# ELU's negative part and the rounding of g moved to ScalarE in a fused attention and two-layer MLP kernel

## The edit

Two output weight blocks and those after them are rounded some steps later. In the last steps, one output tile of step 93 is computed after the seventh block of step 95. In layer 2, ScalarE computes max(0, 1 - Exp(h)) by Relu after the Exp and also rounds g into `g_hi`; VectorE's minimum-and-add and maximum become one instruction, max(-T, h). The last step (95) keeps its old form.

```diff
 W2_STEPS = {ALL - UNITS + _v: _blocks for _v, _blocks in (
-    (1, [(IN, 0)]), (3, [(IN, 1), (IN, 2), (OUT, 0)]), (5, [(IN, 3), (IN, 4), (OUT, 1), (OUT, 2)]),
-    (8, [(IN, 5), (OUT, 3)]), (9, [(OUT, 4)]), (10, [(IN, 6)]), (11, [(IN, 7)]), (12, [(OUT, 5), (OUT, 6)]),
-    (14, [(OUT, 7)]))}
+    (1, [(IN, 0)]), (3, [(IN, 1), (IN, 2), (OUT, 0)]), (5, [(IN, 3), (IN, 4), (OUT, 1)]), (8, [(IN, 5), (OUT, 2)]),
+    (9, [(OUT, 3)]), (10, [(IN, 6)]), (11, [(IN, 7)]), (12, [(OUT, 4), (OUT, 5)]), (14, [(OUT, 6)]), (15, [(OUT, 7)]))}
...
 (fast_step, TensorE)
-                second_product(V - LAG)
+                for o in range(KT if V < 2 * ALL - 1 else KT - 1):
+                    second_tile(V - LAG, o)
...
             seventh_block(2 * ALL - 1)
-            second_tile(2 * ALL - 2, 0)
+            second_tile(2 * ALL - 1 - LAG, KT - 1)
             fourth_block(2 * ALL - 1)
             rows_of_2(2 * ALL - 1, 0).then_inc(h_done, 1)
-            second_tile(2 * ALL - 2, 1)
-            second_tile(2 * ALL - 2, 2)
+            second_product(2 * ALL - 2)
             last_tiles()
...
 (exponential, ScalarE)
-                act.activation(T[V % 2], h_bank(V)[:, 0:2, :], ACT.Exp).then_inc(e_done, 1)
+                act.activation(T[V % 2], h_bank(V)[:, 0:2, :], ACT.Exp).then_inc(e_raw, 1)
+                act.wait_ge(e_raw, fast(V) + 1)
+                act.activation(T[V % 2], T[V % 2], ACT.Relu, scale=-1.0, bias=one[:, :]).then_inc(e_done, 1)
+
+            def round_g(V):
+                act.wait_ge(g_done, V + 1)
+                act.wait_ge(y_unit, V - 1)
+                act.activation(g_hi[V % 2][:, :, :], T[V % 2], ACT.Copy).then_inc(g_hi_done, 1)
...
 (step V of layer 2, ScalarE)
                     exponential(V - 1)
                     keep_prefix(V, 2)
-                    if V == 2 * ALL - 1:
-                        last_exponential(1)
                     if unit == UNITS - 1:
                         drain_tile(group, 0)
                         drain_tile(group, 1)
+                    round_g(V - 1)
+                    if V == 2 * ALL - 1:
+                        last_exponential(1)
...
 (split_g, VectorE)
-                dve.tensor_copy(g_hi[i][:, :, :], T[i]).then_inc(g_hi_done, 1)
+                if V < ALL:
+                    dve.tensor_copy(g_hi[i][:, :, :], T[i]).then_inc(g_hi_done, 1)
...
 (elu, VectorE)
-                dve.tensor_scalar(T[i], T[i], 1.0, -1.0, ALU.min, ALU.add).then_inc(elu_step, 1)
-                dve.wait_ge(elu_step, V - ALL + 1)
-                dve.tensor_tensor(T[i], h_bank(V)[:, 0:2, :], T[i], ALU.max).then_inc(g_done, 1)
+                dve.scalar_tensor_tensor(T[i], T[i], -1.0, h_bank(V)[:, 0:2, :], ALU.mult, ALU.max).then_inc(g_done, 1)
```

More of the change, by code:

```diff
@@ L124, in attention_mlp @@
         w_sums = sb("w_sums", [128, EXTRA, 128])[:, :, :]
+        one = sb("one", [128, 1])
         T = [mid[:, i * 1024:(i + 1) * 1024].rearrange("p (t n) -> p t n", t=2) for i in range(2)]
@@ L266, in attention_mlp @@
                                                          sem("atan_done"), sem("sin_done"))
-        e_done, elu_step = sem("e_done"), sem("elu_step")
+        e_raw, e_done, elu_step = sem("e_raw"), sem("e_done"), sem("elu_step")
         g_done, g_hi_done, g_split, y_unit, y_tile, y_free = (sem("g_done"), sem("g_hi_done"), sem("g_split"),
@@ L270, in attention_mlp @@
         x2_hi_done, x2_done = sem("x2_hi_done"), sem("x2_done")
-        last_halves, scores_half = sem("last_halves"), sem("scores_half")
+        last_halves, scores_half, one_set = sem("last_halves"), sem("scores_half"), sem("one_set")
         w_form, w_forms, x_form, x_forms = sem("w_form"), sem("w_forms"), sem("x_form"), sem("x_forms")
@@ L703, in _ @@
             x_forms_of(0)
+            pool.memset(one[:, :], 1.0).then_inc(one_set, 1)
             for n in range(UNITS):
@@ L1298, in _ @@
                     group, unit = divmod(V - LAG, UNITS)
+                    if V == ALL + 1:
+                        act.wait_ge(one_set, 1)
                     keep_prefix(V - 1, 3)
@@ L1533, in last_elu @@
                 dve.tensor_scalar(part, part, 1.0, -1.0, ALU.min, ALU.add).then_inc(elu_step, 1)
-                dve.wait_ge(elu_step, u + 2 - t)
+                dve.wait_ge(elu_step, 2 - t)
                 dve.tensor_tensor(part, h_bank(V)[:, t, :], part, ALU.max).then_inc(g_done, 1)
```

## The computation

```python
def reference(**kwargs):
    ...
    attn_out = _attn_ref(**attn_kwargs)
    x = attn_out.transpose(0, 2, 1, 3).reshape(B * S, H * D)
    x = _moe_ref(x=x, **moe_kwargs)      # h = x @ w_in; g = h * tanh(softplus(h)); g @ w_out
    return _moe2_ref(x=x, **moe2_kwargs)

def _moe2_ref(x, w_in, w_out):
    h = x @ w_in
    g = np.where(h > 0.0, h, 1.0 * (np.exp(np.minimum(h, 0.0)) - 1.0))
    return (g @ w_out).astype(np.float32)
```

## The kernel as it stood

| | |
|---|---|
| time, median of 3 runs | 853.73 us (853.71 to 853.92) |
| the profiled execution's own time; its span | 852.77 us; 851.2 us |
| TensorE matmuls busy | 844.8 us, 99% of the span |
| VectorE, ScalarE busy | 582.4 us (68%), 458.1 us (54%) |
| chain that ended last | TensorE 96%, ScalarE 1%, VectorE 1% |
| granted clock of TensorE | 1.00 of full speed |
| TensorE's waits from 440 us on that the profile names | two for `g_lo`: 0.53 us at 453.2, 0.91 us at 838.6 |
| ScalarE busy, 600 to 700 us | 37.75 of 100 us |

### One profiled run, no edit

One profiled execution on the slowest core, in us unless ns is written; L12 is line 12 of the kernel. 1 busy time (PEld: TensorE's weight loads), 2 busy tenths in 40 slices (PEclk: granted clock), 3 DMA queues, 4 the chain that ended last, 5 costly groups with the idle time before them and its releaser, 6 DMA issues.

```text
span 851.2 us, 15735 instructions
## 1 busy us (share of the span) xinstructions
PE 844.8 (99%) x6681; PEld 718.7 (84%) x6681; DVE 582.4 (68%) x700; ACT 458.1 (54%) x627; POOL 181.6 (21%) x153
## 2 busy tenths in 40 slices
PE   9999999999999999999999999999999999999998
PEld 7888888888888888888888888888888888888886
DVE  8998766655666665544666887677676676676674
ACT  6787665566666656666887552343343343343322
POOL 3753244332324433202321111002001001000000
PEclk9999999999999999999999999999999999999999
DMA  9533431222133122202231301101101101100101
GB/s 325 192 125 110 150 118 58 64 91 63 55 88 124 59 64 90 64 1 47 94 108 60 112 20 38 37 1 38 38 1 38 38 1 38 38 1 1 38 1 37
DMA packets 23096, 56.71 MB, mean 67 GB/s; under 512 B 6128, under 2 KB 8432, under 8 KB 23024
## 3 DMA queue, kind: packets, MB, share of 16 engines
q1 hardware_dynamic: 17856, 44.87, 16.0%
q10 hardware_dynamic: 5168, 10.82, 3.6%
HBM read 44.28 MB, written 9.44 MB: 63 GB/s over the span
## 4 chain that ended last, share of the span: by engine, by line
PE 96%; ACT 1%; DVE 1%; issue 0%; DMA 0%; ACTq 0%; POOL 0%; DVEq 0%; POOLq 0%
PE y_ps L928 44%; PE h_ps L891 22%; PE h_ps L973 11%; PE a_ps L973 11%; PE a_ps L748 2%; PE a_ps L725 1%; PE a_ps L738 1%; PE y_ps L755 1%; PE h_ps L713 1%; PE y_ps L891 1%; PE h_ps L768 0%; DMA w_raw<-in_w_out 0%; DVE g_lo L1485 0%; ACT mid L1269 0%; PE a_ps L780 0%
## 5 line engine op out<-in xcount | busy, mean ns | idle before, releaser
L928 PE MATMUL y_ps<-g_hi,wout_hi 128*128 128x512 f32 x576 | 224.6, 390 | 1.4 <-DVE g_lo L1485 1.4
L928 PE MATMUL y_ps<-g_lo,wout_hi 128*128 128x512 f32 x576 | 224.1, 389 | 0.0
L928 PE MATMUL y_ps<-g_hi,wout_lo 128*128 128x512 f32 x576 | 224.1, 389 | 0.0
L891 PE MATMUL h_ps<-x_split,win_hi 128*128 128x512 f32 (+1 forms) x576 | 177.1, 389 | 0.1
L1492 DVE TENSOR_TENSOR mid<-mid 128x1024 f32<-128x1024 f32 x48 | 59.6, 1241 | 135.7 <-ACT mid L1211 135.7
L1485 DVE TENSOR_TENSOR g_lo<-mid,g_hi 128x1024 fp32r<-128x1024 f32 x95 | 144.2, 1518 | 3.2
L928 PEld LDWEIGHTS y_ps<-g_hi,wout_hi 128*128 128x128 f32 x576 | 108.1, 188 | 25.6 <-DVE g_lo L1485 2.8
L928 PEld LDWEIGHTS y_ps<-g_hi,wout_lo 128*128 128x128 f32 x576 | 108.1, 188 | 22.5
L928 PEld LDWEIGHTS y_ps<-g_lo,wout_hi 128*128 128x128 f32 x576 | 108.1, 188 | 22.4
L891 PEld LDWEIGHTS h_ps<-x_split,win_hi 128*128 128x128 f32 x576 | 105.8, 188 | 22.0 <-DVE x_split L1415 0.2
L1269 ACT ACTIVATE mid<-h_ps,neg_ln 128x1024 f32<-128x1024 f32 x47 | 52.6, 1120 | 122.7 <-PE h_ps L891 122.7
(11 more groups left out here) (189 smaller groups left out, 1311.6 us busy)
## 6 DMA issues: line engine op xcount, KB each, us to landing
att<-in_att SPq DMA_DIRECT2D x20, 584.0 KB, 5.2
att<-in_att SPq DMA_DIRECT2D x20, 512.0 KB, 3.6
w_raw<-in_w_in SPq DMA_DIRECT2D x16, 384.0 KB, 4.6
w_raw<-in_w_out SPq DMA_DIRECT2D x16, 384.0 KB, 4.1
x_dram<-mid ACTq DMA_DIRECT2D x6, 768.0 KB, 3.6
x_raw<-x_dram SPq DMA_DIRECT2D x5, 768.0 KB, 4.4
out<-mid ACTq DMA_DIRECT2D x5, 768.0 KB, 3.8
mid<-in_first_T SPq DMA_DIRECT2D x2, 512.0 KB, 5.4
```

The source lines that it names most:

```text
L891: m = nc.tensor.matmul(ps, a, b_, start=n == 0, stop=n == len(terms) - 1)
L928: m = nc.tensor.matmul(y_ps[:, o, :], a, b_, start=first and j == 0, stop=last and j == 2, skip_group_check=True)
```

## A guess before measuring

TensorE, busy 99% of the span, was taken to bound the kernel, with ScalarE's order deciding its waits. The terms 8.6 + 2.9 - 0.5 = 11.0 us gave 864.7 us, range 859.5 to 868.5.

## On the chip

Change in run time: +1.6%.

The changed kernel takes 868.06 us (median of 4 runs, 866.29 to 870.25); the kernel before takes 853.82 us in the same comparison. The ratio is 1.016, with a 95% interval of 1.0145 to 1.0175: slower by about 14 us.

The account below looks back on a forecast made before the run.

Parts of the forecast that it names:

- The held queue: Layer 2, five steps with x copies: ScalarE's rounding delays fourth prefix copy; TensorE waits 1.7 us each, 8.6 us together.
- The weight steps: Early layer 2, six steps with weight copies behind the rounding: each overruns its slack by 0.2 to 1.0 us, 2.9 together.
- The ordinary steps: Layer 2 steps without x or weight copies: only the fourth prefix copy waits behind the rounding and still fits, no loss.
- The moved weight block and the moved tile: Before layer 2, the block removes a 0.5 us wait; at the end, the tile gains little, about 1 us idle reappears.
- The other side: Layer 2: copies find room after all and both old waits vanish, giving 852.2 us; chance of faster 0.06.

## Review

### Why the prediction was right

The prediction was 864.7 us with a range of 859.5 to 868.5; the measured 868.06 us lies in it, 0.44 us below its upper end, and two of the four executions (868.75 and 870.25 us) lie above it. It said that the rounding of g, now on ScalarE, holds the copies behind it in ScalarE's program, and that TensorE waits for a prefix copy that comes after those.

**The main cause.** ScalarE's rounding of g cannot start before VectorE's maximum ends, and ScalarE works in program order. So in each step of layer 2 its queue is held for about 1.02 us of waiting and 1.06 us of rounding, behind a Relu of 1.15 us. In the five steps that also round a group of x, the x copies are pushed back (in the third of them they start 4.47 us after the Exp and no longer 1.19 us after it); the prefix copy behind them is late, and in each of the five TensorE waits 1.65 us for it by the record. These five steps lose 9.6 of the 13.7 us that layer 2 lost; six steps with weight copies in the same place lose the rest. With the rounding alone put back on VectorE, and the Relu left on ScalarE, the kernel took 852.70 us, and layer 2's stretch went from 388.3 back to 374.6 us, its length before the change. That run shows the cause outright.

**The held queue: mechanism right, size a little small.** The prediction priced the Relu as the Exp, 1.03 us; it takes 1.15 us. It had the x copies pushed by 3.2 us; they moved by 4.47 - 1.19 = 3.28 us. It had 1.7 us for each x step; the fourth block starts 1.81 us late against the Exp. From one x step to the next, eight steps, it was (626.91 - 499.87) / 2 = 63.52 us before, from the Exps of the first and the third such step, and is 711.12 - 645.69 = 65.43 us after, so each one costs 1.91 us, and five cost 9.6 us where 8.6 were predicted. The records name 1.65 us of the 1.91. The rest can be read from the rows of the kernel before, where nothing waits: the group of matmuls ahead of the fourth block is

```profile
631.82 0.52 PE L973 MATMUL h_ps<-x_split,more_late 128*128 128x256 f32 x3
```

and ends at 632.34 by its record, while the fourth block starts at 632.18 already, 0.16 us earlier. The named wait counts only from the record's end, so those 0.16 us are lost besides; and the first two matmuls behind a wait take 0.50 us in place of 0.40 us. Together that is 0.26 us, the whole difference.

**The weight steps.** Predicted: six steps, 0.2 to 1.0 us each, 2.9 us together. The trace has six waits there, of 0.19, 0.60, 0.60, 0.92, 0.19 and 0.19 us, 2.7 us by the record; what the stretch lost beyond the x steps is 13.7 - 9.6 = 4.1 us. So the term was 1.2 us too small; the surplus over the record, (4.1 - 2.7) / 6 = 0.23 us for each wait, is close to the 0.26 us of the x steps. The prediction did not work out its six sizes one by one, so that the recorded waits nearly match them is in part luck. The sixth of these steps (step 55, 0.19 us) has a weight copy only because the change moved the weight blocks. When the copies were issued ahead of the rounding, these waits all vanished.

**The ordinary steps.** The prediction said that a step with no x or weight copies still fits. It does: but for the last step none of the others shows a wait, though ScalarE's busy time rose from 37.75 to 60.44 us of the 100 us from 600 on. An engine 60% busy delays TensorE only where its order puts something needed behind something late.

**The moved weight block and the moved tile.** The prediction gave the first 0.5 us and the second nothing, since the late prefix copies would bring the idle time at the end back. The wait of 0.53 us before layer 2 is gone in the trace of the changed kernel, and at the end TensorE waits 0.82 us for a prefix copy where it waited 0.91 us for the rest of g. The two moves alone, with ELU and rounding as before, took 851.95 us (ratio 0.9974, 0.9963 to 0.9984) and left no wait at either place: the second move has its worth, but not together with the rounding on ScalarE.

**What the sum leaves.** 13.7 us in layer 2 less 0.5 us before it and 0.1 us at the end make 13.1 of the 14.2 us between the medians, where the prediction's sum was 11.0 us; both of its large terms came out too small, and no error in it made up for another. The remaining 1 us goes with TensorE's clock: the two executions of the changed kernel with a mean granted clock of 1.00 took 866.29 and 867.37 us, on average 13.0 us above 853.82 us, and the other two, at 0.998 and 0.997, took longer. Why the clock falls in some executions stays open; the kernel before has such executions too.

**The other side.** Had prefix copies not been what releases the fourth block, both old waits would have gone and 852.2 us been left. The trace names ScalarE's prefix copy for all 12 new waits.

**What is not the cause.** The Relu by itself is not: without it, and with the rounding still on ScalarE, the kernel took 863.93 us, 11.3 us lost in layer 2 (some 1.6 us of them with a lower granted clock of TensorE for about 4 us in that execution). ScalarE's work alone is not: with the rounding on VectorE, but ScalarE made to wait at its old place for VectorE's maximum, layer 2 still lost 5.1 us with 0.71 us of wait in each x step; the other 8.6 of the 13.7 us come only when the 1.06 us of the rounding stand behind that wait. And the order alone gives some of it back: with the x and weight copies issued ahead of the rounding, all instructions on the same engines, layer 2 lost 7.3 us and the kernel took 860.46 us. A still later place for the rounding, behind the two prefix copies that TensorE needs next, was worse, 872.21 us: the rest of g, which VectorE computes from the rounding, then came late, and in VectorE's program the addition that completes the next h stands behind it. So no place tried on ScalarE was free of cost; whether there is one, with VectorE's order changed as well, was not tried.

By the Trainium skill, ScalarE: Activation LUTs, section "What ACT_TABLE_LOAD costs", an activation with a pointer operand for its bias takes about 280 ns and 0.833 ns for each element of a row, and with immediate scale and bias 186 ns and the same slope; for 1024 elements these are estimates of 1.13 and 1.04 us. The trace agrees: the Relu with its bias tile takes 1.152 us, the rounding without one 1.060 us. The Trainium skill, ScalarE: Activation LUTs, section "Rules for kernel authors", gives relu and max to VectorE. The trace agrees as far as it goes: VectorE's minimum-and-add took 0.694 us where ScalarE's Relu takes 1.152 us. Yet with the Relu kept on ScalarE and the rounding back on VectorE, layer 2's stretch was no longer than before, and the kernel was 0.75 us longer than with the two moves alone (852.70 against 851.95 us).

### What to carry to other kernels

When work moves to an engine with time to spare, ask what stands behind it in that engine's program, and when the moved instruction's own input arrives: an in-order engine that waits holds everything behind it. Price the steps with extra work one by one, for the ordinary step may fit and a few others, five of 48 here, may carry most of the loss. A step that passes from one engine to another and back (Exp, maximum, rounding, remainder) takes its waits into both engines' queues.

### What the runs showed of the hardware

A wait of TensorE costs more than the record's idle time: 1.91 us between x steps for a named wait of 1.65 us in the changed kernel, and in the run where ScalarE only waited for VectorE's maximum, without the rounding, 702.07 - 637.57 = 64.50 us between x steps, less 63.52, is 0.98 us for a named wait of 0.71 us. The 0.26 us on top are the 0.16 us by which the records of successive matmuls overlap when nothing waits, and the 0.10 us more that the first two matmuls behind a wait take. A delay can also cost time with no wait named: with the x copies ahead of the rounding, the fourth block one step behind an x step shows no idle time,

```profile
711.20 0.52 PE L974 MATMUL a_ps<-x_split,more_late 128*128 128x256 f32 x3
711.73 0.50 PE L974 MATMUL h_ps<-x_more,win_hi 128*128 128x256 f32 x2
```

but starts 0.53 us after the group ahead of it, where 0.36 us is usual, and takes 0.50 us. Between its x steps stand 703.51 - 638.90 = 64.61 us, 1.09 us more than the 63.52 us of the kernel before: 0.53 us are named, 0.26 us come on top of them, and about 0.27 us are this unnamed delay. The distance between two like steps therefore measures a loss better than the sum of named waits.

The Relu read and written in place by ScalarE right behind the Exp started 0.03 us after the Exp's end, so a dependent step on one engine costs next to nothing here, while each hand-over in this chain is paid by whatever stands behind it.
